# Splitting an inner product around the transposes, with more dataless products and two small reorderings, in an attention and mixture-of-experts kernel

### What does this kernel compute?

```python
def _attn_ref(q, k, v):
    scores = scale * np.matmul(q, k.transpose(0, 1, 3, 2))
    scores = np.where(masks[None, :, :, :], scores, -1000000000.0)
    scores = scores - np.max(scores, axis=-1, keepdims=True)
    attn = np.exp(scores)
    attn = attn / (np.sum(attn, axis=-1, keepdims=True) + 1e-09)
    return np.matmul(attn, v)
...
def _moe_ref(x, domain_probs, w1, w2):
    p = domain_probs / (domain_probs.sum(-1, keepdims=True) + 1e-09)
    for e in range(E):
        h = np.maximum(x @ w1[e], 0.0)
        out += p[:, e:e + 1] * (h @ w2[e])
    return out
...
def _moe2_ref(x, w_in, w_out, a, b):
    h = x @ w_in
    P = a[0] + a[1] * h + a[2] * h2 + a[3] * h3
    Q = 1.0 + np.abs(b[0]) * np.abs(h) + np.abs(b[1]) * h2
    g = P / (Q + 1e-06)
    return g @ w_out
```

### What does the change do?

Four edits. In the first two slots of the expert part (`k == 0`, `f` 0 and 2), the first three of the four steps of the second inner product are issued before the turns and the last one behind them; the parts before stood together behind the turns. The counts of dataless products before the values of the first four pairs go from 1, 3, 6, 1 to 4, 4, 7, 3. On VectorE the tenth head's inverse (`HEADS + 1`) goes ahead of the masks of the next pair. On GpSimd the last mask is made before the tenth head's normalisation instead of one weight split behind it.

```diff
-FILLERS = (1, 3, 6, 1)
+FILLERS = (4, 4, 7, 3)
...
-            def inner_product(k, f):
+            def inner_product(k, f, part=range(DC)):
                 s, (e, t0, n) = k * FC + f, ITER[k]
-                before = s - H_BANKS
-                if before >= S0:
-                    pe.wait_ge(h_used, before - S0 + 1)
-                elif before >= 0:
-                    pe.wait_ge(lo_moe, before + 1)
-                if is_first(k):
-                    pe.wait_ge(w1_lo_done, e * FC + f + 1)
-                if f == 0 and e == MOE:
-                    pe.wait_ge(x2_lo, (t0 + n) // P)
-                for dc in range(DC):
+                if part[0] == 0:
+                    before = s - H_BANKS
+                    if before >= S0:
+                        pe.wait_ge(h_used, before - S0 + 1)
+                    elif before >= 0:
+                        pe.wait_ge(lo_moe, before + 1)
+                    if is_first(k):
+                        pe.wait_ge(w1_lo_done, e * FC + f + 1)
+                    if f == 0 and e == MOE:
+                        pe.wait_ge(x2_lo, (t0 + n) // P)
+                for dc in part:
                     if f == 0 and e == 0:
                         pe.wait_ge(xa_lo, k * PAIRS + dc + 1)
...
-                last.then_inc(inner, 1)
+                if part[-1] == DC - 1:
+                    last.then_inc(inner, 1)
...
                     if k == 0 and f == 0:
                         pe.wait_ge(masked, HEADS + 2)
                         scores(w + 1)
+                    if not (k or f >= LAG):
+                        inner_product(k, f + 1, range(DC - 1))
 
                     pe.wait_ge(masked, min(2 * w + 4, UNITS * HEADS))
                     turn(w)
                     if k or f >= LAG:
                         outer_of_slot(k, f)
                     else:
-                        inner_product(k, f + 1)
+                        inner_product(k, f + 1, range(DC - 1, DC))
                     values(w)
...
+                    if k == 0 and f == 0:
+                        invert(HEADS + 1)
                     if more and not (k == 0 and f == 2):
                         mask(2 * w + 2)
                         mask(2 * w + 3)
                     if f:
                         attention_lo(w - 1)
-                    if k == 0 and f == 0:
-                        invert(HEADS + 1)
...
             low_w1(0, 1)
+            make_mask(3)
             normalise(HEADS + 1)
             low_w1(0, 2)
-            make_mask(3)
             low_w1(0, 3)
```

### What did one profiled run look like?

How to read it: one execution, slowest core, us unless ns; L and a number is a source line. 1 busy time by engine, 2 the same in 40 slices (tenths; PEclk the granted TensorE clock), 3 DMA queues, 4 the chain that set the end, 5 groups by cost and what they waited for, 6 DMA issues and landing times.

```text
span 665.1 us, 9845 instructions
## 1 busy us (share of the span) xinstructions
PE 652.9 (98%) x3746; PEld 586.6 (88%) x3746; DVE 307.8 (46%) x601; ACT 303.1 (46%) x755; POOL 216.4 (33%) x217
## 2 busy tenths in 40 slices
PE   6899999999999999999999999999999999999997
PEld 5788888999999999999999999999999999999996
DVE  7565544212121212121212121215988888889896
ACT  6787564222211222211222211236778787877774
POOL 5685121233300233310133310135632466642221
PEclk9899999999999999999999999999999999999999
DMA  9637200001320002310001320002410000001011
GB/s 324 215 133 278 72 15 1 1 0 64 127 63 1 1 0 65 127 63 1 1 0 64 126 65 1 1 0 64 127 64 1 1 1 1 1 1 48 1 47 49
DMA packets 14104, 36.84 MB, mean 55 GB/s; under 512 B 2856, under 2 KB 3880, under 8 KB 14056
## 3 DMA queue, kind: packets, MB, share of 16 engines
q1 hardware_dynamic: 14056, 36.20, 16.2%
HBM read 33.84 MB, written 2.36 MB: 54 GB/s over the span
## 4 chain that ended last, share of the span: by engine, by line
PE 93%; ACT 2%; DVE 1%; issue 1%; POOL 1%; DMA 0%; POOLq 0%; DVEq 0%; ACTq 0%
PE ps_h L393 45%; PE ps_o L410 44%; ACT scratch L495 2%; PE ps_a L336 1%; PE ps_b L370 1%; PE ps_o L370 1%; PE ps_q L348 1%; DMA scratch<-in_qk_dil 0%; POOL scratch L887 0%; PE ps_a L431 0%; PE ps_a L348 0%; DVE acc L735 0%; DVE scratch L673 0%; PE ps_b L431 0%; POOL w_lo L903 0%
## 5 line engine op out<-in xcount | busy, mean ns | idle before, releaser
L393 PE MATMUL ps_h<-x_hi,w_hi 128*128 128x384 f32 (+1 forms) x608 | 202.3, 333 | 0.0
L393 PE MATMUL ps_h<-x_hi,w_lo 128*128 128x384 f32 (+1 forms) x608 | 200.2, 329 | 0.0
L393 PE MATMUL ps_h<-x_lo,w_hi 128*128 128x384 f32 (+1 forms) x608 | 199.5, 328 | 0.0
L720 DVE SCALAR_TENSOR_TENSOR h_lo<-ps_h,h_hi 128x384 fp32r<-128x384 f32 (+1 forms) x104 | 54.8, 527 | 271.3 <-ACT h_hi L518 271.2
L518 ACT ACTIVATE h_hi<-ps_h 128x384 fp32r<-128x384 f32 (+1 forms) x104 | 48.5, 467 | 285.3 <-PE ps_h L393 285.3
L410 PE MATMUL ps_o<-w_hi,h_lo 128*128 128x512 f32 x432 | 170.8, 395 | 0.0
L410 PE MATMUL ps_o<-w_lo,h_hi 128*128 128x512 f32 x432 | 170.5, 395 | 0.0
L410 PE MATMUL ps_o<-w_hi,h_hi 128*128 128x512 f32 x432 | 169.2, 392 | 0.3 <-POOL h_lo L914 0.3
L903 POOL TENSOR_TENSOR w_lo<-raw,w_hi 128x512 fp32r<-128x512 f32 x48 | 61.9, 1289 | 214.0 <-ACT w_hi L524 213.4
L393 PEld LDWEIGHTS ps_h<-x_hi,w_hi 128*128 128x128 f32 x608 | 115.0, 189 | 7.3
L393 PEld LDWEIGHTS ps_h<-x_lo,w_hi 128*128 128x128 f32 x608 | 115.0, 189 | 5.6
(11 more groups left out here) (85 smaller groups left out, 575.4 us busy)
## 6 DMA issues: line engine op xcount, KB each, us to landing
raw<-in_weights SPq DMA_DIRECT2D x48, 512.0 KB, 3.5
scratch<-in_qk_dil SPq DMA_DIRECT2D x8, 352.0 KB, 6.1
scratch<-in_qk_plain SPq DMA_DIRECT2D x8, 304.0 KB, 4.7
out_t<-acc SPq DMA_DIRECT2D x9, 256.0 KB, 2.1
scratch<-in_v_dil SPq DMA_DIRECT2D x8, 208.0 KB
scratch<-in_v_plain SPq DMA_DIRECT2D x8, 192.0 KB, 5.4
prob<-in_probs SPq DMA_DIRECT2D x1, 18.0 KB, 13.2
a_sb<-in_a SPq DMA_DIRECT2D x1, 2.0 KB, 10.8
```

What stands on the lines that cost most here:

```text
L393: last = nc.tensor.matmul(h_of(k, f), w[:, f, dc, :], x, start=dc == 0 and i == 0, stop=dc == DC - 1 and i == 2)
L720: nc.vector.scalar_tensor_tensor(out=h_lo[:, s % RING, 0:n], in0=h_of(k, f), scalar=0.0, in1=h_hi[:, s % RING, 0:n].bitcast(F32), op0=ALU. ...
```

### How fast was the old version?

| | |
|---|---|
| time, median of 3 runs | 666.76 us (665.49 to 668.25) |
| profiled execution: time | 666.85 us |
| profiled execution: span | 665.1 us |
| TensorE (PE) busy | 652.9 us, 98% |
| VectorE (DVE), ScalarE (ACT), GpSimd (POOL) busy | 307.8, 303.1, 216.4 us |
| PE busy from 0 to 20, 20 to 40, 40 to 60 us | 14.29, 17.06, 20.00 us |
| granted PE clock from 15 to 17, 29 to 31, 33 to 35 us | 0.50, 0.50, 1.00 |
| ACT busy from 7 to 21 us | 14.00 of 14 us |

### Faster or slower?

The edit hardly moved the run time (-0.46%).

The changed kernel takes 663.90 us (median of 8 runs, 663.62 to 664.03) against 666.79 us (8 runs, 665.17 to 668.25): ratio 0.9954, 95% interval 0.994 to 0.9968, so 2.9 us or 0.46% less. The profiled execution took 663.62 us, with a span of 661.8 us.

What follows compares the result with a forecast made beforehand. TensorE's losses before about 40 us were taken to bound the span. First values 3.3 us earlier, part given back to ScalarE's copies, left 2.9 us: 666.8 less 2.9 is 663.9 us, range 662.3 to 665.6.

Steps and rivals of the forecast that it cites:

- TensorE is gapless after 40 us: From about 40 us TensorE is busy at full clock, so the span shrinks by what it loses before that.
- The first slot's product with the values: First expert slot: both turns run at about 27.1, values start near 28.3 instead of 31.6, 3.3 us earlier.
- The half clock costs 1.2 us: First expert slot: second inner product takes 2.65 us at clock 0.50, where one at full clock takes 1.43.
- Both the filled wait and the earlier inverse are needed: First slot: nine products, about 1.1 us, fill the mask wait; the earlier inverse lets the tenth head's normalisation end by 26.9.
- ScalarE gives some back in the second slot: Transposed copies end near 34.5 instead of 36.47; TensorE waits some 0.9 us; second values come 2.9 us earlier, not 3.3.
- GpSimd moves up by 2.6 us: GpSimd runs about 2.6 us earlier, its weights had 2 us or more in hand, so the gain lasts to the end.
- The early dataless products: Up to about 23 us ScalarE feeds the score pipeline; more dataless products there only fill waits, worth nothing.

Runs made afterwards that it cites:

- the kernel with the split alone: Kernel before with only the inner products split around the turns, old dataless counts; 665.60 us, ratio 0.9984, twelve runs on three levels.
- three variants of the change: Changed kernel with old dataless counts, 663.95 and 663.96 us; kernel before with the split alone, 665.60 us; with the VectorE and GpSimd reordering alone, 664.47 us.

### Why was the prediction right?

The forecast was 663.9 us and the kernel took 663.90 us, against 666.79 before. The main cause: the change removes two idle waits of TensorE in the first expert slot (1.17 us for masks, 0.77 us for the tenth head's normalisation) and, with them, the half clock at which the following inner product ran. About half of the 2.9 us is shorter waiting and half is clock: with the waits only filled, with products that carry no data, the kernel took 665.52 us instead of 666.99. That the forecast met the median to the hundredth is luck, for its terms are off by up to 0.3 us, and the kernel before falls onto three levels (665.4 to 665.7, 666.75 to 667.13, 668.2 to 668.6 us) of which the forecast started from the middle one.

- *TensorE is gapless after 40 us, so what it loses earlier is all that counts.* Right. From 40 to 640 us it is busy 600.00 of 600 us before and after. In the traces the second slot's values come 2.99 us earlier, once 0.26 us is taken off by which the trace after is early from its first load on, and the medians differ by 2.89.
- *The first slot's product with the values would start near 28.3 instead of 31.6.* Right: 28.09, or 28.35 with these 0.26 us put back. The waits are gone and the granted clock from 29 to 31 us reads 1.00 instead of 0.50.
- *The half clock costs 1.2 us, the difference between an inner product of 2.65 and one of 1.43 us.* Right in kind, a little small. With dataless products (of the identity, into a bank that is overwritten) put into the two waits, and nothing else made earlier, the time fell from 666.99 to 665.52 us: 1.5 us. The values behind the inner product were slow too (0.96 us instead of 0.72). In the kernel before the fall does not seem certain: 9 of its 54 runs take 665.4 to 665.7 us, the time of the kernel with the filled waits; none of the nine was profiled. So at full clock the change of the schedule is worth 1.6 us (665.46, the median of those nine, to 663.90), and the clock the other 1.3 us of the 2.9, or 1.5 against the middle level of the 54.
- *Both the filled wait and the earlier inverse are needed.* Right, and the runs size them. Putting nine of the twelve matmuls ahead of the turns (TensorE's transposes), alone, reached 664.88 us at full clock (the median of its six lowest runs), the reordering on VectorE and GpSimd alone 664.47 us: 0.6 and 1.0 us under 665.46, which add up. Of the reordering only the inverse matters: with it put back the kernel took 664.93 us, with the last mask put back 663.94 us. The forecast gave the mask's place nothing, and it is worth nothing.
- *ScalarE gives some back in the second slot: a new wait of 0.9 us, second values near 34.5.* Right, with the wait a little smaller: 0.68 us, and 34.16, or 34.42 with the 0.26 us put back. ScalarE's copies ended 2.1 us earlier, where 1.9 was counted. With one weight copy moved from ScalarE to VectorE the kernel took 663.58 us; with two it took 662.95 us, and the wait was 0.16 us.
- *GpSimd moves up by 2.6 us and its weights come in time to the end.* Right: its first pair of outer weight splits starts at 33.77 instead of 36.71, 2.7 us earlier with the 0.26 us taken off, and in neither trace does TensorE wait for a weight.
- *The early dataless products (counts 4, 4, 7, 3 instead of the old 1, 3, 6, 1) give nothing.* Right for the median, wrong for the runs as a whole; this is the step that fell short. Alone they made 666.99 us of 666.94, and without them the changed kernel took 663.95 and 663.96 us. But I took the early half clock, from about 14.7 to 18.1 us in the profile before, to be free because ScalarE sets the pace there. That holds for a fall as short and as early as this one. In one run of the changed kernel with the old counts the fall lasted from 13.5 to 23.7 us, twelve dataless passes took 2.82 us instead of 1.53, ScalarE had to wait, and the run took 666.77 us instead of 663.95. With the old counts 24 of 85 runs lie above the level that the first slot explains (15 of 54 of the kernel before, 9 of 31 of three variants of the change; one of the nine, of 666.59 us, read full clock); with the new counts none of 68 does. The spread fell from 3.1 to 0.4 us for both reasons: with the new counts alone it was still 1.7 us (665.44 to 667.09), from the first slot, and with the old counts in the changed kernel 3.0 us (663.81 to 666.77).

Of the two waits neither alone brought the clock down in the runs made with the new counts of early dataless products: with only the 1.17 us wait left, none of 7 runs, with only the 0.77 us wait, none of 8; with both, 9 of 12. With the old counts and only the 1.17 us wait left it was none of 6. How much idle time is too much for the clock was not measured.

The highest level of the kernel before, 668.2 to 668.6 us, was not caught in a profile. It lies 1.4 us above the middle one, about as much as an early fall from 13.9 to 20.7 us cost the kernel with the split alone (666.14 instead of 664.9 us). But 12 of its 15 runs read 0.995 over the span, no less than the profiled run of 666.85 us, whose early fall was short and free; only 3 read 0.992, and these could also be one long early fall with none in the first slot, like the one that cost 2.8 us above. So a longer early fall does not explain most of them. A short one that comes later and costs more would fit, but no trace shows it.

The moment of the fall is not set by the kernel's work alone: in four profiles of kernels with the same work up to 23 us and the old counts the early fall begins at 13.5, 13.9, 14.5 and 14.7 us, and in a fifth it does not come at all. The Trainium skill, page "TensorE: Matmul & The Clock Gate", section "What's actually happening", has the gate watch activity in stretches that run on freely and do not restart with the kernel, so that the moment of a change differs from run to run. These traces agree with that. That the times of one program fall onto separate levels 1.4 to 1.5 us apart fits it too, but no run shows that this is the reason.

### What carries over to other kernels?

Where TensorE is nearly always busy, look for its short waits and for the clock behind them: here two waits of 1.94 us together cost up to 1.5 us more through the clock in the work that followed. Work that is ready belongs into such a wait, and behind it products that carry no data, no more than the wait holds (7 ahead of one pair's values were free, 14 cost 0.6 us). Look at the levels of single runs, not at the median alone: they tell a loss that comes and goes with the clock from one that is always there.

### What did the runs show of the hardware that was not expected?

The clock fell behind waits as short as 1.17 and 0.77 us, 1.94 us together, and by the times in most runs but not in all: the kernel before with only more early dataless products had 9 of 12 runs at 666.96 to 667.09 us and 3 at 665.44 to 665.48, with nothing between. The profiled run, of 667.01 us, reads 0.50 from 29 to 31 us.

Rare executions are slow from end to end: 1,299.94, 1,651.21, 1,657.96 and 3,665.07 us, of three kernels, the one before among them. The profiled run of the kernel with 14 dataless products took 1,657.96 us. In the chain of that run an inner product of twelve 128x384 matmuls takes 5.45 us:

```profile
268.49 5.45 PE ps_h L394 x12
```

In the kernel before it takes 2.10 us:

```profile
422.23 2.10 PE ps_h L393 x12
```

Only TensorE is slower. It is busy 1,649.2 us instead of 652.9, while VectorE, ScalarE and GpSimd are busy 313, 309 and 215 us, within 2% of the kernel before, and all its waits together are 6.9 us. The clock can't be told: the record reads 1.0 over the span, but the two profiles taken of such executions (1,657.96 and 3,665.07 us) have no row of the granted clock at all, as every other profile of this case has, so the 1.0 is no evidence of full clock. What slows such an execution stayed open, a low clock among the possible causes.
